# Results turned by the DMA's 16-bit transpose, with GpSimd splitting and rejoining the words, in place of TensorE turns

### What does this kernel compute?

```python
w = exp(weight_gen - max); w = w / (sum(w) + 1e-9)          # per token and head, 7 taps
x = einsum('bshk,bskhg->bshg', w, windows_of(x_padded))     # 8192 tokens x 192
h = x @ w_in1;  y = where(h > 0, h, exp(min(h, 0)) - 1) @ w_out1
h = y @ w_in2;  out = (h * clip(h + 3, 0, 6) / 6) @ w_out2
```

### What does the change do?

For tiles 0 to 14 TensorE no longer turns z and ScalarE no longer copies o. POOL splits each 32-bit word of z_main and z_tail into its 16-bit halves (after the cuts of steps 7 and 8), one DMA from the SyncE queue transposes twelve 128x128 blocks of 16-bit elements from SBUF to SBUF, and POOL rejoins the halves in o_tile (after the cuts of steps 12 and 13). POOL waits for the transpose before the cut of step 12. SyncE's loop is written out, with the transpose ahead of each store. The last tile is turned on TensorE as before.

```diff
+        z_halves = sb("z_halves", [P, 2 * blocks, P], U16)
+        o_halves = sb("o_halves", [P, 2 * blocks, P], U16)
...
+                sp.wait_ge(z_split, 2 * (t + 1))
+                sp.dma_start_transpose(o_halves[:, :, :], z_halves[:, :, :].rearrange("p b k -> p (b k)")
+                                       ).then_inc(o_turned, 16)
                 sp.wait_ge(o_ready, 2 * (t + 1))
...
-                phase(c0 + steps // 2, 0, t + 2, 0, 0, (1, 1, t, 1), z_turns(t, 2 * t + 2))
+                phase(c0 + steps // 2, 0, t + 2, 0, 0, (1, 1, t, 1))
...
-                    if 9 <= f < 11:
-                        copy_o(t, 1, f - 9)
...
+            def split_z(t, part):
+
+                src, dst = ((z_main, halves_main), (z_tail, halves_tail))[part]
+                n = (2 * cols, cols)[part]
+                nc.gpsimd.tensor_copy(z_halves[:, dst, :].rearrange("p (h b) k -> p h (b k)", h=2),
+                                      src[:, :].bitcast(U16).rearrange("p (c h) -> p h c", h=2)).then_inc(z_split, 1)
+
+            def join_o(t, part):
+                words = o_tile[:, :, :].rearrange("p r d -> p (r d)").bitcast(U16).rearrange(
+                    "p (r d h) -> p r d h", d=d_model, h=2)
+                for h in range(2):
+                    if part == 0:
+                        dst = words[:, :, 0:P, h]
+                        src = o_halves[:, h * tile_rows:(h + 1) * tile_rows, :]
+                    else:
+                        n = blocks - tile_rows
+                        dst = words[:, :, P:d_model, h].rearrange("p (u c) d -> p c u d", c=n)
+                        at = 2 * tile_rows + h * n
+                        src = o_halves[:, at:at + n, :].rearrange("p c (u d) -> p c u d", u=2)
+                    ins = nc.gpsimd.tensor_copy(dst, src)
+                    if h == 1:
+                        ins.then_inc(o_ready, 1)
+
+            def results_ready(t, f):
+
+                if f == 7:
+                    pool.wait_ge(z_copied, 2 * (t + 1))
+                    if not (isinstance(t, int) and t == 0):
+                        pool.wait_ge(o_turned, 16 * t)
+                if f == 8:
+                    pool.wait_ge(z_summed, 2 * (t + 1))
+                if f == 12:
+                    pool.wait_ge(o_turned, 16 * (t + 1))
+                    if not (isinstance(t, int) and t == 0):
+                        pool.wait_ge(o_stored, 16 * t)
+
+            def results(t, f):
+
+                if 7 <= f < 9:
+                    split_z(t, f - 7)
+                if 12 <= f < 14:
+                    join_o(t, f - 12)
...
+                    if s >= steps:
+                        results_ready(t, s - steps)
                     cut_g(pair + t * pair + s, s % steps)
+                    if s >= steps:
+                        results(t, s - steps)
```

More of the change, by code:

```diff
@@ L30 @@
 F32R = mybir.dt.float32r
+U16 = mybir.dt.uint16
 ALU = mybir.AluOpType
@@ L203, in build_program @@
         z_summed = sem("z_summed")
-        z_turned = sem("z_turned")
+        z_split = sem("z_split")
+        o_turned = sem("o_turned")
         o_ready = sem("o_ready")
@@ L328, in _ @@
             load_chunk(7)
[L329 to L334, removed]
+            for t in range(tiles - 1):
+                if t < tiles - 3:
+                    load_gen(t + 3)
+                    sp.wait_ge(att, (t + 2) * ATT_OPS + ATT_X)
+                    sp.dma_start(x_tile[:, :, :],
+                                 x_rows[:, (t + 3) * tile_rows - halo:(t + 4) * tile_rows, :]).then_inc(x_loaded, 16)
+                sp.wait_ge(z_split, 2 * (t + 1))
+                sp.dma_start_transpose(o_halves[:, :, :], z_halves[:, :, :].rearrange("p b k -> p (b k)")
+                                       ).then_inc(o_turned, 16)
                 sp.wait_ge(o_ready, 2 * (t + 1))
-                sp.dma_start(out_rows[:, bass.ds(t * tile_rows, tile_rows), :], o_tile[:, :, :]).then_inc(o_stored, 16)
-            for t in range(tiles - 3, tiles):
-                sp.wait_ge(o_ready, 2 * (t + 1) + (1 if t == tiles - 1 else 0))
                 sp.dma_start(out_rows[:, t * tile_rows:(t + 1) * tile_rows, :], o_tile[:, :, :]).then_inc(o_stored, 16)
+            sp.wait_ge(o_ready, 2 * tiles + 1)
+            sp.dma_start(out_rows[:, (tiles - 1) * tile_rows:, :], o_tile[:, :, :]).then_inc(o_stored, 16)
             sp.wait_ge(o_stored, 16 * tiles)
@@ L583, in x_ready_to_turn @@
                     pe.wait_ge(y_summed, t)
-            def z_ready_to_turn(t):
-                pe.wait_ge(z_copied, 2 * (t + 1))
-                pe.wait_ge(z_summed, 2 * (t + 1))
             def x_turns(t, n):
@@ L592, in x_turns @@
                         12: (lambda: turn_half_done(n), lambda: turn_end(x_block, 0, x_turned), None, None)}.get
-            def z_turns(t, n):
-                return {8: (lambda: z_ready_to_turn(t), lambda: turn_begin(z_block, 1),
-                            lambda: turn_half_done(n), lambda: turn_end(z_block, 1, z_turned))}.get
             pe.wait_ge(id_ready, 1)
@@ L612, in round_trip @@
                 c0 = steps + t * steps
-                phase(c0, 1, t, 1, 1, (0, 0, t + 1, 0), x_turns(t + 2, 2 * t + 1), chunk0)
+                phase(c0, 1, t, 1, 1, (0, 0, t + 1, 0), x_turns(t + 2, t + 1), chunk0)
                 if chunk0 is not None:
                     pe.wait_ge(stage_lo, 8 * chunks)
-                phase(c0 + steps // 2, 0, t + 2, 0, 0, (1, 1, t, 1), z_turns(t, 2 * t + 2))
+                phase(c0 + steps // 2, 0, t + 2, 0, 0, (1, 1, t, 1))
             round_trip(0, chunks)
@@ L624, in _ @@
             phase(last_c, 1, tiles - 2, 1, 1, (0, 0, tiles - 1, 0))
-            phase(last_c + steps // 2, 1, tiles - 1, 0, 0, (1, 1, tiles - 2, 1),
-                  z_turns(tiles - 2, 2 * (tiles - 2) + 1))
+            phase(last_c + steps // 2, 1, tiles - 1, 0, 0, (1, 1, tiles - 2, 1))
             end_c = last_c + steps
@@ L724, in round_y, with copy_z @@
                 nc.scalar.activation(dst, src, ACT.Copy).then_inc(y_hi_ready, 1)
-            def copy_z(phase_no, acc, part):
+            def copy_z(t, acc, part):
                 if part == 0:
-                    act.wait_ge(up_main, steps // 2 * phase_no)
+                    act.wait_ge(up_main, steps // 2 * (2 * t + 3))
+                    if not (isinstance(t, int) and t == 0):
+                        act.wait_ge(z_split, 2 * t)
                 src, dst = [(acc_tail[acc][tail:P, :], z_low), (acc_main[acc][:, :], z_main[:, :])][part]
                 nc.scalar.activation(dst, src, ACT.Copy).then_inc(z_copied, 1)
[L733 to L743, removed]
             def phase(q0, c0, tile1, side=None):
@@ L815, in during_l1 @@
                     if 5 <= f < 7:
-                        copy_z(2 * t + 3, 1, f - 5)
-                    if 9 <= f < 11:
-                        copy_o(t, 1, f - 9)
+                        copy_z(t, 1, f - 5)
                 phase(q0, q0c, None, during_l2)
@@ L838, in during_last @@
                 if 5 <= f < 7:
-                    copy_z(phases - 1, 1, f - 5)
-                if 9 <= f < 11:
-                    copy_o(tiles - 2, 1, f - 9)
+                    copy_z(tiles - 2, 1, f - 5)
             phase(last_q, last_q // 2, None, during_last_but_one)
@@ L848, in _ @@
             act.wait_ge(last_acc, 1)
+            act.wait_ge(z_split, 2 * (tiles - 1))
             for c in (slice(0, 3 * P), slice(3 * P, cols)):
@@ L1114, in cut_g @@
                                         ALU.subtract).then_inc(lo_ready, 1)
+            halves_main, halves_tail = slice(0, 2 * tile_rows), slice(2 * tile_rows, 2 * blocks)
+            def split_z(t, part):
[27 more added lines that the diff above has]
+                    pool.wait_ge(o_turned, 16 * (t + 1))
+                    if not (isinstance(t, int) and t == 0):
+                        pool.wait_ge(o_stored, 16 * t)
[4 more added lines that the diff above has]
+                    join_o(t, f - 12)
             for n, s in enumerate(starts):
@@ L1136, in _ @@
             for q in range(2 * pair):
+                if q >= pair + steps:
+                    results_ready(0, q - pair - steps)
                 cut_g(q, q % steps)
@@ L1139, in _ @@
                     cut_weight(n)
+                if q >= pair + steps:
+                    results(0, q - pair - steps)
             with pool.Fori(1, tiles - 2) as t:
                 for s in range(pair):
+                    if s >= steps:
+                        results_ready(t, s - steps)
                     cut_g(pair + t * pair + s, s % steps)
+                    if s >= steps:
+                        results(t, s - steps)
             for s in range(pair - 1):
+                if s >= steps:
+                    results_ready(tiles - 2, s - steps)
                 cut_g(pair * (tiles - 1) + s, s % steps)
+                if s >= steps:
+                    results(tiles - 2, s - steps)
```

### Where does the old version spend its time?

How to read it: one execution, slowest core, us unless ns; L and a number is a source line. 1 busy time by engine, 2 the same in 40 slices (tenths; PEclk the granted TensorE clock), 3 DMA queues, 4 the chain that set the end, 5 groups by cost and what they waited for, 6 DMA issues and landing times.

```text
span 1183.2 us, 27469 instructions
## 1 busy us (share of the span) xinstructions
PE 1160.4 (98%) x10102; PEld 1087.3 (92%) x10102; DVE 854.8 (72%) x1200; ACT 751.8 (64%) x1299; POOL 725.1 (61%) x554
## 2 busy tenths in 40 slices
PE   4999999999999999999999999999999999999998
PEld 3877899999999989989999998999999999898997
DVE  6779586886868779587795868868687695876443
ACT  4876665657566576666656666575665756666564
POOL 6787665565655656556565655656556565565554
PEclk9999999999999999999999999999999999999999
DMA  7321001000000001000010000100000010000000
GB/s 198 101 67 34 2 18 35 18 33 0 17 33 17 33 0 37 13 17 33 7 43 0 17 33 17 33 0 17 33 17 33 0 47 4 13 0 14 2 1 27
DMA packets 15694, 31.60 MB, mean 27 GB/s; under 512 B 1462, under 2 KB 9780, under 8 KB 15664
## 3 DMA queue, kind: packets, MB, share of 16 engines
q1 hardware_dynamic: 15664, 31.19, 8.2%
HBM read 24.89 MB, written 6.29 MB: 26 GB/s over the span
## 4 chain that ended last, share of the span: by engine, by line
PE 93%; POOL 3%; DVE 1%; ACT 1%; DMA 1%; SPq 1%; issue 0%; DVEq 0%; ACTq 0%
PE h L365 28%; PE acc L414 19%; PE h L382 15%; PE acc L395 12%; PE acc L424 10%; PE acc L404 7%; POOL g_lo L1113 2%; DMA stage_out<-in_moe_w_out 1%; POOL in_lo L1107 1%; PE acc L470 1%; PE acc L474 1%; ACT g_hi L686 0%; POOL out_lo L1107 0%; DVE g_full L952 0%; DVE pre L943 0%
## 5 line engine op out<-in xcount | busy, mean ns | idle before, releaser
L1113 POOL TENSOR_TENSOR g_lo<-g_full,g_hi 128x512 fp32r<-128x512 f32 x511 | 685.2, 1341 | 444.7 <-ACT g_hi L686 444.5
L686 ACT ACTIVATE g_hi<-g_full 128x512 fp32r<-128x512 f32 x512 | 322.6, 630 | 107.6 <-PE acc L424 99.9
L956 DVE SCALAR_TENSOR_TENSOR g_full<-pre,h 128x512 f32<-128x512 f32 x256 | 174.1, 680 | 137.2 <-ACT pre L673 137.1
L943 DVE TENSOR_SCALAR pre<-h 128x512 f32<-128x512 f32 x240 | 165.8, 691 | 143.1 <-PE h L382 142.0
L670 ACT ACTIVATE pre<-pre 128x512 f32<-128x512 f32 x240 | 151.9, 633 | 168.8 <-DVE pre L943 166.6
L673 ACT ACTIVATE pre<-h 128x512 f32<-128x512 f32 x256 | 153.5, 600 | 129.1 <-PE h L382 125.9
L365 PE MATMUL h<-feed_hi,in_lo 64*128 64x512 f32 x512 | 203.5, 398 | 2.5 <-DVE g_full L952 1.7
L382 PE MATMUL h<-feed_hi,in_lo 64*128 64x512 f32 x512 | 203.6, 398 | 0.0
L395 PE MATMUL acc<-g_lo,out_tail 64*128 64x512 f32 x508 | 200.0, 394 | 2.2 <-POOL g_lo L1113 2.2
L382 PE MATMUL h<-feed_tail,in_tail_hi 64*128 64x512 f32 x512 | 201.5, 394 | 0.0
L404 PE MATMUL acc<-g_lo,out_tail 64*128 64x512 f32 x508 | 201.5, 397 | 0.0
(11 more groups left out here) (128 smaller groups left out, 3276.6 us busy)
## 6 DMA issues: line engine op xcount, KB each, us to landing
x_tile<-in_x SPq DMA_DIRECT2D x14, 960.0 KB
result<-o_tile SPq DMA_DIRECT2D x16, 384.0 KB, 2.3
stage_out<-in_moe_w_out SPq DMA_DIRECT2D x8, 384.0 KB, 4.6
stage_in<-in_moe_w_in SPq DMA_DIRECT2D x8, 256.0 KB, 2.8
gen<-in_weight_gen SPq DMA_DIRECT2D x16, 112.0 KB, 2.2
stage_tail<-in_moe_w_in SPq DMA_DIRECT2D x16, 64.0 KB, 2.8
stage_tail<-in_moe_w_in SPq DMA_DIRECT2D x8, 128.0 KB, 3.8
x_tile<-in_x SPq DMA_DIRECT2D x1, 768.0 KB
```

The lines of the kernel that those rows point to most:

```text
L686: nc.scalar.activation(g_hi[:, f % RING, :], g_full[:, f % RING, :], ACT.Copy).then_inc(hi_ready, 1)
L943: nc.vector.tensor_scalar(pre[:, f % RING, :], h_bank[f % RING][:, :], 0.0, None, ALU.min).then_inc(min_ready, 1)
L956: nc.vector.scalar_tensor_tensor(out=g_full[:, slot, :], in0=pre[:, slot, :], scalar=1.0, in1=h_bank[slot][:, :], op0=ALU.min, op1=ALU.mul ...
L1113: nc.gpsimd.tensor_tensor(g_lo[:, slot, :], g_full[:, slot, :], g_hi[:, slot, :].bitcast(F32), ALU.subtract).then_inc(lo_ready, 1)
```

### How fast was the old version?

| | before |
|---|---|
| median of three runs | 1185.46 us |
| profiled execution, time | 1184.77 us |
| its span | 1183.2 us |
| PE (TensorE matmul) busy | 1160.4 us, 98% |
| DVE (VectorE) busy | 854.8 us, 72% |
| ACT (ScalarE) busy | 751.8 us, 64% |
| POOL busy | 725.1 us, 61% |
| POOL's cuts g_lo, 511 of 128x512 | 685.2 us, mean 1341 ns |
| share of PE in the chain that ended last | 93% |

### Did it help?

Slower: a run takes 0.6% more time than it did.

The changed kernel takes 1192.61 us (median of six runs, 1191.36 to 1193.71) against 1185.31 us for the kernel before beside it: 7.3 us slower, ratio 1.006 with a 95% interval of 1.005 to 1.007.

A forecast was written before the change was run, and what follows sets the result against it. The prediction took TensorE, busy 98% of the span, to bound the kernel: 1185.5 us, minus 7 us for the turns, plus 15 x 0.7 us lost to POOL's copies, gives 1189 us, range 1178 to 1235 us.

The forecast's parts named there:

- TensorE bounds the kernel; the turns cost 0.46 us a tile, not their busy time: TensorE, step pair with the turns: 4.89 us against 4.43 us for the next, so removing them gains 7 us in all.
- An odd step's cut has 0.26 us of slack, so a copy ahead of it may take 1.45 us: POOL before an odd cut: idle 1.19 us, and TensorE takes the cut 0.26 us after its end.
- up to 1.15 and 1.6 us: TensorE's loss a tile: up to 1.15 us from the main rejoin's two copies, up to 1.6 us from the two splits.
- 0.7 us lost a tile, in all 15 tiles: TensorE's assumed loss to POOL's splits and main rejoin, taken near the low end of their ranges: 15 x 0.7 us.
- The transpose counted as just in time: DMA transpose, wanted 6.6 us after the splits: slower than the 2.3 us store, counted as costing nothing; 10 us would cost some 50.

### Why the change made the kernel slower, and where the prediction was right

**Main cause.** Per tile the change takes 0.47 us of turns from TensorE and puts 4.7 us of copies on POOL, whose cuts (the subtractions that make g_lo) feed TensorE. The rejoin copies behind the cuts of steps 12 and 13 make POOL late at the start of the next phase, where VectorE runs the taps of the convolution (its multiplies and adds). Under the taps, copies and cuts stretch: two cuts took 3.93 us, where the same two took 2.97 us in the kernel before and 2.60 us in a tile without taps. TensorE waited, and one step pair (two steps that it takes side by side) took 5.32 us instead of 4.43, in 13 of the 15 tiles. With the rejoin left out, splits and transposes kept, the kernel took 1176.59 us against 1192.61 us; with the same copies begun one step earlier and spread over three steps it took 1183.54 us; with the taps of that phase made one-input operations, 1182.57 us, and there the one tile whose taps kept two inputs had its long pair, 5.34 us, again. In the last two tiles that are turned this way VectorE has no taps, and the same copies cost TensorE nothing. Whether it is the second input or VectorE's being busier that stretches POOL's work most, no run separates.

**The account.** A tile takes 72.36 us after and 71.74 us before: 0.62 us more in 13 tiles. The stretch behind them, with the two tiles without taps, takes 130.8 us after (from 1059.0 us to the end of the span) and 132.2 us before (from 1051.0 us): 1.4 us less. 13 x 0.62 - 1.4 = 6.7 us; measured 7.3 us between the medians, 6.6 us between the spans of the two profiled executions.

**TensorE bounds the kernel; the turns cost 0.46 us a tile, not their busy time: right.** The pair that held them went from 4.89 to 4.42 us. Without the rejoin the kernel is 8.2 us faster than before, where the prediction's sum had 7 us.

**An odd step's cut has 0.26 us of slack, so a copy ahead of it may take 1.45 us: right to about 0.1 us, and the copies are near the cheap end.** The two copies of the main rejoin took 1.44 us and cost TensorE 0.14 us, and in the tiles without taps 1.46 us and nothing; the splits took 1.04 and 0.62 us and cost 0.08 us in one tile, 0.05 to 0.2 us over the 13. The prediction allowed up to 1.15 and 1.6 us.

**0.7 us lost a tile, in all 15 tiles: the size was off, and its place.** Measured are 0.08 + 0.14 + 0.89 = 1.11 us in 13 tiles and nothing in two: 14 us where the sum had 10.5. The step that failed is that the tail's rejoin was left out of the count: only the main rejoin and the splits were held against a slack, and these cost 0.22 us of the 0.7. The tail's rejoin stands behind the cut of step 13, ahead of an even cut, and by its own length it fits: 0.86 us in the tile without taps, where TensorE lost nothing. What made it the largest loss is the company of the taps, which stretched it to 1.59 us and the two cuts behind it by 1.33 us together, against that tile. That the total still came out near, 1189 against 1192.61 us, is therefore luck in part: what was counted cost 0.22 us in place of 0.7, what was not counted 0.89 us, and the gain of 7 us was a little too small as well (8.2 us).

The Trainium skill says in its page "GPSIMD Engine Reference", section Specifications, that POOL shares its SBUF interfaces with VectorE, in contention with VectorE's operations in a two-port mode or with two inputs from SBUF. The trace agrees: a cut took 1.30 us without taps beside it and 1.97 us, on average of two, under them.

**The transpose counted as just in time: too cautious.** It landed 3.2 us after its issue, at 451.1 us, 3.7 us before the cut of step 12. Neither POOL nor TensorE waited for it in the changed kernel. The prediction held that it must be slower than the plain store of as many bytes, by an unknown factor. The Trainium skill, "Advanced Engine Details and Errata", section X-Bar Transpose, says that transposing DMAs are as fast as regular ones. Here the transpose, from SBUF to SBUF, took 3.2 us and the store of the same 384 KB, from SBUF to the result, 2.5 us: longer by 28%, so the trace agrees only roughly.

### What carries over to other kernels?

Before moving work to a half-idle engine, look up whose input that engine makes and how much slack its result has at each step: 0.47 us taken from the bounding engine was outweighed by copies that made a feeder late. Price the moved work beside what will run next to it, not alone, and look for the place in the period where a backlog can drain; a tile that lacks the neighbour's work, like the last ones here, shows both prices in one trace. Where two engines stretch each other's work, the same copies one step earlier can be worth more than the change itself: 9 us here.

### What was not expected of the hardware?

With the rejoin cut down to two elements a copy, a POOL copy took 0.92 us while VectorE ran a two-input operation, and ended within 0.05 us of it, against 0.19 us alone, in each of 13 tiles: here even so small an operation on POOL lasted until VectorE's operation beside it had ended. A DMA transpose of twelve 128x128 blocks of 16-bit elements, SBUF to SBUF, took 1.41 us to issue and 3.2 us to land, with hardly any spread over 15 of them (3.2 to 3.3 us).
